# Two stages of a transformer block in one program: expert prefetch feeds the gated stage

## The chip, the core and the metric

One core of a Trainium2 chip. The metric is device time in microseconds of one launch of the kernel. Engines are named as in the profile: PE is TensorE (PEld its weight loads), ACT is ScalarE, DVE is VectorE, POOL is GpSimd, SP is SyncE; all transfers of this kernel are issued by SyncE or, where rows are gathered or scattered by index, by GpSimd.

## The reference

Attention with a score threshold gives 2304 tokens of 512 values. A router picks two of eight experts for each token; the gated stage follows on the weighted sum of the two expert outputs:

```python
for e in range(E):
    for k in range(2):
        mask = top2[:, k] == e
        h = np.maximum(x[mask] @ w1[e], 0.0)              # w1[e]: 512 x 1024
        out[mask] += top2_w[mask, k, None] * (h @ w2[e])  # w2[e]: 1024 x 512
...
a = x @ w1                                                # moe2 weights: 512 x 1024
b = x @ w2                                                # 512 x 1024
h = a * b @ w3                                            # w3: 1024 x 1024
return (h @ w_out)                                        # w_out: 1024 x 512
```

## The kernel before

`attention` and `routing` come first; `routing` also forms the product `w3 @ w_out` in `w34_dram`, finds how many units of 640 tokens there are (eight here; each unit belongs to one expert) and writes the expert of each unit into `unit_expert`, with 7 in the unused places.

Every product is made of three matmuls in fp32r: each operand is split into an upper half (`_hi`, a ScalarE copy that rounds) and a lower half (`_lo`, the difference, on VectorE or GpSimd).

`experts` loops over the units with run-time count `n`. In one round TensorE multiplies the unit's tokens by the expert's first weights (line 1094), then by the second ones, five tiles of 128 tokens (line 1106). Meanwhile SyncE loads the weights of the next unit as soon as the lower halves of the present ones are made (`load`, line 1007), ScalarE and GpSimd split the next unit's first weights (lines 1113, 1042), GpSimd gathers the next unit's tokens (line 1036) and TensorE transposes them (line 1074). This runs one unit past the last: the weights of expert 7 are loaded once more, `w1` of them is split, tokens are gathered and transposed, and nothing uses them. GpSimd scatters each finished tile to `y_dram` with an indirect DMA (line 1058) and waits for all five stores at the end of a round.

`gated` works on six chunks of 384 tokens. Its weights come in six pieces of 1 MB: the first two are loaded into `keep.raw` by SyncE at the start of `experts`, the other four are issued behind the first reloads (line 1248). ScalarE makes the upper half of each piece (line 1373), VectorE three quarters of the lower half (line 1431), GpSimd one quarter (line 1277). The first chunk's rows are reloaded from `y_dram` in six DMAs, two for each 128 tokens (line 1246); ScalarE scales the first expert's row by its gate (`scale_first`, line 1346), VectorE adds the second (`mix`, line 1392), TensorE transposes (line 1291), ScalarE and VectorE split the result (lines 1337, 1398). All this stands for chunk 0 between the first and the third piece of weights in the order of ScalarE and VectorE. A chunk then has eight column blocks `f`; a block is 24 matmuls (line 1309) for the two products, ScalarE copies the first (line 1353), VectorE multiplies (line 1412), and the product is split again (lines 1368, 1403). TensorE waits at block `f` for the gating multiply of block `f - 2`, because they share PSUM banks. Three tiles of output follow (line 1322). Chunk 0 is written out by itself, chunks 1 to 4 are a loop, the last is again by itself.

Of the kernel before, what the change touches and what calls it, by code (L numbers as in the profile page):

```python
# [10 lines left out]
ALU = mybir.AluOpType  # L11
# [575 lines left out]
def routing(nc, ps, ident, keep, x_dram, w34_dram, w1, w2):  # L587
# [5 lines left out]
    with ExitStack() as ctx:  # L593
# [73 lines left out]
        def _(sp):  # L667
# [7 lines left out]
            for w_raw, w, sem in ((keep.w1_raw, w1, keep.w1_loaded), (keep.w2_raw, w2, keep.w2_loaded)):  # L675
                e = sp.value_load(keep.unit_expert[0:1, 0:1], min_val=0, max_val=NE - 1)
                sp.dma_start(w_raw[:], w.rearrange("e (c p) n -> e p c n", p=P)[bass.ds(e, 1)].rearrange(
                    "a p c n -> p (a c) n")).then_inc(sem, 16)
# [144 lines left out]
        def _(dve):  # L823
# [106 lines left out]
            chain(v.tensor_scalar(urow[:], urow[:], float(NE - 1), None, ALU.min))  # L930
# [24 lines left out]
def gated_piece(w, n):  # L955

    return w[n % 2].rearrange("(c p) f -> p c f", p=P)[:, :, (n // 2) * (DFF // 2):(n // 2 + 1) * (DFF // 2)]

def experts(nc, ps, ident, keep, x_dram, w1, w2, y_dram, gated_w):
# [3 lines left out]
    with ExitStack() as ctx:  # L965
# [30 lines left out]

# [6 lines left out]
        def _(sp):  # L1004
            def load(u, w_raw, w_v, sem):
                e = sp.value_load(keep.unit_expert[0:1, bass.ds(u, 1)], min_val=0, max_val=NE - 1)
                sp.dma_start(w_raw[:], w_v[bass.ds(e, 1)].rearrange("a p c n -> p (a c) n")).then_inc(sem, 16)
# [4 lines left out]
            for i in range(2):  # L1012
                sp.dma_start(keep.raw[i][:], gated_piece(gated_w, i)).then_inc(keep.piece_loaded[i], 16)
# [95 lines left out]

        @block.scalar  # L1110
# [35 lines left out]

        @block.vector
# [25 lines left out]

def gated(nc, ps, ident, keep, y_dram, w1, w2, w34_dram, out):
    out_v = out.rearrange("(t p) n -> t p n", p=P)
    y_v = y_dram[0:2 * TOK, :].rearrange("(c t p) n -> c p t n", p=P, t=GT)

    with ExitStack() as ctx:
        m = Mem(nc, ctx)  # L1180
        w_hi = [m.sb(f"g_w{i}_hi", [P, DC, DFF], F32R) for i in range(2)]
        w_lo = [m.sb(f"g_w{i}_lo", [P, DC, DFF], F32R) for i in range(2)]
        w34_hi = m.sb("g_w34_hi", [P, FC, D], F32R)
        w34_lo = m.sb("g_w34_lo", [P, FC, D], F32R)
        y_rows = [m.sb(f"g_y_rows{i}", [P, GT, D]) for i in range(2)]
        xT_hi = m.sb("g_xT_hi", [P, DC, GW], F32R)
        xT_lo = m.sb("g_xT_lo", [P, DC, GW], F32R)
        a_sb = [m.sb(f"g_a_sb{i}", [P, GW]) for i in range(2)]
        g_sb = [m.sb(f"g_g_sb{i}", [P, GW]) for i in range(2)]
        gT_hi = m.sb("g_gT_hi", [P, FC, GW], F32R)  # L1190
        gT_lo = m.sb("g_gT_lo", [P, FC, GW], F32R)
        o_sb = m.sb("g_o_sb", [P, GT, D])
        gates = [m.sb(f"g_gates{i}", [P, GT]) for i in range(2)]

        w_hi_done = m.sem("g_w_hi_done")
        w_lo_dve = m.sem("g_w_lo_dve")
        w_lo_pool = m.sem("g_w_lo_pool")
        gates_ready = m.sem("g_gates_ready")
        y_first = [m.sem(f"g_y_first{t}") for t in range(GT)]
        y_loaded = [m.sem(f"g_y_loaded{i}") for i in range(2)]  # L1200
        scaled = m.sem("g_scaled")
        mixed = m.sem("g_mixed")
        xT_done = m.sem("g_xT_done")
        xT_hi_done = m.sem("g_xT_hi_done")
        xT_lo_done = m.sem("g_xT_lo_done")
        a_done = m.sem("g_a_done")
        b_done = m.sem("g_b_done")
        a_copied = m.sem("g_a_copied")
        g_done = m.sem("g_g_done")
        gT_hi_done = m.sem("g_gT_hi_done")  # L1210
        gT_lo_done = m.sem("g_gT_lo_done")
        o_done = m.sem("g_o_done")
        o_copied = m.sem("g_o_copied")
        o_stored = [m.sem(f"g_o_stored{t}") for t in range(GT)]

        block = ctx.enter_context(nc.Block())

        hc = DFF // 2
        pieces = []  # L1220
        for n in range(4):
            f = slice((n // 2) * hc, (n // 2 + 1) * hc)
            stage = keep.raw[n][:] if n < 2 else keep.w1_raw[:, 2 * (n - 2):2 * (n - 1), :].rearrange(
                "p a (b c) -> p (a b) c", c=hc)
            pieces.append((gated_piece((w1, w2), n), stage, w_hi[n % 2][:, :, f], w_lo[n % 2][:, :, f]))
        for h in range(2):
            r = slice(4 * h, 4 * h + 4)
            pieces.append((w34_dram.rearrange("(c p) n -> p c n", p=P)[:, r, :], keep.w2_raw[:, r, :],
                           w34_hi[:, r, :], w34_lo[:, r, :]))
        NP = len(pieces)  # L1230

        @block.sync
        def _(sp):
            def load_rows(c):

                for i in range(2):
                    sp.dma_start(y_rows[i][:], y_v[bass.ds(GC * i + c, 1)].rearrange("a p t n -> p (a t) n"))\
                        .then_inc(y_loaded[i], 16)

            for t in range(GT):  # L1240
                begin_at(sp, o_stored[t], 16)
            for i in range(2):
                begin_at(sp, y_loaded[i], 16)
            for t in range(GT):
                for i in range(2):
                    sp.dma_start(y_rows[i][:, t, :], y_dram[TOK * i + t * P:TOK * i + (t + 1) * P, :]).then_inc(y_first[t], 16)  # L1246
            for n in range(2, NP):
                sp.dma_start(pieces[n][1], pieces[n][0]).then_inc(keep.piece_loaded[n], 16)

            def chunk(c, last_one=False):  # L1250
                if not last_one:
                    sp.wait_ge(mixed, GT * c + GT)
                    wait_alone(sp, xT_done, GT * c + GT, keep.passed)
                    load_rows(c + 1)
                for t in range(GT):
                    sp.wait_ge(o_copied, GT * c + t + 2)
                    sp.dma_start(out_v[bass.ds(GT * c + t, 1)].rearrange("a p n -> p (a n)"), o_sb[:, t, :])\
                        .then_inc(o_stored[t], 16)

            with sp.Fori(0, GC - 1) as c:  # L1260
                chunk(c)
            chunk(GC - 1, True)
            for t in range(GT):
                sp.wait_ge(o_stored[t], 16 * GC + 16)

        @block.gpsimd
        def _(pool):
# [260 lines left out]
```

## Time and profile before

| | us |
|---|---|
| median of 3 runs | 1225.11 (1223.23 to 1225.83) |
| the profiled execution, its own time | 1225.5 |
| its span | 1223.7 |
| TensorE matmul busy | 1168.1 (95%) |
| ScalarE busy | 500.8 (41%) |
| VectorE busy | 474.1 (39%) |
| GpSimd busy | 468.2 (38%) |

The span runs from the first to the last instruction of the profiled execution; 1.8 us of its time lie around it. Times in the rows are us from the start of the span unless they are marked ns. A lower-case q behind an engine (SPq, POOLq) means its instruction queue: instructions that issue transfers or set and await semaphores.

### The profile page before, as it was taken

How to read it: one execution, taken by the hardware profiler on the slowest of the kernel's cores; microseconds unless marked ns; L12 is line 12 of the kernel's file. 1: busy time of each engine (PE TensorE's matmuls, PEld its weight loads, DVE VectorE, ACT ScalarE, POOL GpSimd, SP SyncE). 2: the span in 40 equal slices, each digit the busy share in tenths (PEclk: the TensorE clock that was granted, in tenths of full speed). 3: DMA queues.
4: the chain of work that ended last, by engine and by line, in shares of the span. 5: the costliest groups of instructions: out<-in, count | busy, mean ns of one | idle time of the engine just before them, and what ended most of it. 6: DMA issues, size and time to landing. Idle time of an engine off the chain costs nothing. (4 is left out here: it accounts for less than half of the span.)

```text
span 1223.7 us, 20519 instructions
## 1 busy us (share of the span) xinstructions
PE 1168.1 (95%) x6960; PEld 1008.5 (82%) x6960; DVE 474.1 (39%) x1005; ACT 500.8 (41%) x941; POOL 468.2 (38%) x538
## 2 busy tenths in 40 slices
PE   5999999999899799999999999999949999999998
PEld 4667677676798698999989898989738999998997
DVE  7778787777357321212112121212043131221311
ACT  4676677677450343333333333334252121222211
POOL 4766766764220444645555554545431000000000
PEclk9999999999899799999999999999969999999999
DMA  5342342330415533332423232343260201012000
GB/s 182 99 144 88 130 148 101 138 108 24 147 54 189 193 118 120 112 132 95 142 86 137 94 129 99 123 141 89 95 244 6 78 9 69 20 57 77 9 18 26
DMA packets 59347, 124.56 MB, mean 102 GB/s; under 512 B 10097, under 2 KB 18289, under 8 KB 59313
## 3 DMA queue, kind: packets, MB, share of 16 engines
q1 hardware_dynamic: 52512, 101.83, 24.3%
q0 software_dynamic: 6800, 22.29, 5.4%
q8 instruction: 20, 0.33, 0.1%
q14 instruction: 15, 0.11, 0.0%
HBM read 102.08 MB, written 22.02 MB: 101 GB/s over the span
## 5 line engine op out<-in xcount | busy, mean ns | idle before, releaser
L1042 POOL TENSOR_TENSOR e_w_lo<-k_w_raw,e_w_hi 128x512 fp32r<-128x512 f32 (+1 forms) x97 | 160.8, 1673 | 76.1 <-ACT e_w_hi L1113 75.2
L1094 PE MATMUL ps<-e_xT_hi,e_w_hi 128*128 128x320 f32 x512 | 159.1, 311 | 0.2 <-issue 0.2
L1094 PE MATMUL ps<-e_xT_lo,e_w_hi 128*128 128x320 f32 x512 | 158.9, 310 | 0.0
L1094 PE MATMUL ps<-e_xT_hi,e_w_lo 128*128 128x320 f32 x512 | 158.9, 310 | 0.0
L1167 DVE SCALAR_TENSOR_TENSOR e_hT_lo<-ps,e_hT_hi 128x320 fp32r<-128x320 f32 x128 | 63.0, 492 | 199.4 <-ACT e_hT_hi L1134 199.4
L1309 PE MATMUL ps<-g_xT_hi,g_w_hi 128*128 128x384 f32 x384 | 130.1, 339 | 4.4 <-DVE g_g_sb L1412 3.0
L502 DVE TENSOR_REDUCE neg_max<-ps 128x1 f32<-128x576 f32 x144 | 109.0, 757 | 63.2 <-PE ps L328 58.8
L1309 PE MATMUL ps<-g_xT_lo,g_w_hi 128*128 128x384 f32 x384 | 129.6, 337 | 0.0
L1309 PE MATMUL ps<-g_xT_hi,g_w_lo 128*128 128x384 f32 x384 | 129.6, 337 | 0.0
L1106 PE MATMUL ps<-e_w_hi,e_hT_hi 128*128 128x512 f32 x320 | 128.2, 401 | 0.0
L1106 PE MATMUL ps<-e_w_hi,e_hT_lo 128*128 128x512 f32 x320 | 125.0, 391 | 0.0
L1106 PE MATMUL ps<-e_w_lo,e_hT_hi 128*128 128x512 f32 x320 | 124.8, 390 | 0.0
L513 DVE SCALAR_TENSOR_TENSOR prob<-ps,thr,expo 128x576 f32<-128x576 f32 x144 | 116.1, 806 | 1.5 <-ACT expo L444 0.6
L1134 ACT ACTIVATE e_hT_hi<-ps 128x320 fp32r<-128x320 f32 x128 | 56.1, 438 | 136.2 <-PE ps L1094 136.2
L461 ACT ACTIVATE pT<-ps 128x512 f32<-128x512 f32 x144 | 86.2, 599 | 50.0 <-PE ps L352 46.0
L444 ACT ACTIVATE expo<-ps,neg_max 128x576 f32<-128x576 f32 x144 | 105.7, 735 | 0.0
L1094 PEld LDWEIGHTS ps<-e_xT_hi,e_w_hi 128*128 128x128 f32 x512 | 96.8, 189 | 0.8 <-issue 0.6
L1094 PEld LDWEIGHTS ps<-e_xT_lo,e_w_hi 128*128 128x128 f32 x512 | 96.8, 189 | 0.3
L1152 DVE TENSOR_TENSOR e_xT_lo<-ps,e_xT_hi 128x512 fp32r<-128x512 f32 x45 | 31.1, 691 | 169.5 <-ACT e_xT_hi L1117 168.7
L1094 PEld LDWEIGHTS ps<-e_xT_hi,e_w_lo 128*128 128x128 f32 x512 | 96.7, 189 | 0.0
L328 PE MATMUL ps<-k_hi,q_st 128*128 128x288 f32 x256 | 84.8, 346 | 10.2 <-DVE q_st L572 9.8
L1412 DVE TENSOR_TENSOR g_g_sb<-ps,g_a_sb 128x384 f32<-128x384 f32 x48 | 26.7, 557 | 167.9 <-PE ps L1309 167.9
(201 smaller groups left out, 2348.5 us busy)
## 6 DMA issues: line engine op xcount, KB each, us to landing
k_w_raw<-in_moe_w SPq DMA_DIRECT2D x18, 2048.0 KB, 8.4
a_q_raw<-in_q SPq DMA_DIRECT2D x15, 640.0 KB, 4.3
a_k_raw<-in_k SPq DMA_DIRECT2D x15, 576.0 KB, 5.3
g_y_rows<-y_scratch SPq DMA_DIRECT2D x10, 768.0 KB, 6.1
v_sb<-in_v SPq DMA_DIRECT2D x16, 352.0 KB, 2.8
k_raw<-x_scratch SPq DMA_DIRECT2D x18, 256.0 KB, 2.6
out<-g_o_sb SPq DMA_DIRECT2D x18, 256.0 KB, 2.1
x_scratch<-e_x_rows SPq DMA_DIRECT2D x16, 256.0 KB, 2.3
```

Source lines behind the costliest of these rows:

```text
L328: last = nc.tensor.matmul(slot(t)[:, half, :], q_st[par][:, t % 2, cols], kT[par][:, t % 2, a:b], start=(r == 0), stop=(r == 1))
L444: nc.scalar.activation(expo[(par + t) % 2][:].rearrange("p (a c) -> p a c", a=2), slot(t), ACT.Exp, bias=neg_max[:, s:s + 1], scale=1.0).t ...
L461: nc.scalar.activation(dst, src, ACT.Copy).then_inc(main_copied, 1)
L502: nc.vector.tensor_reduce(out=neg_max[:, s:s + 1], in_=slot(t), op=ALU.max, axis=mybir.AxisListType.XY, negate=True).then_inc(max_done, 1)
L513: nc.vector.scalar_tensor_tensor(out=prob[unit_slot(par, t)][:, a:a + SEQ].rearrange("p (a c) -> p a c", a=2), in0=slot(t), scalar=thr[:, ...
L1042: nc.gpsimd.tensor_tensor(lo[:, c, :], raw[:, c, :], as_f32(hi[:, c, :]), ALU.subtract).then_inc(lo_sem, 1)
L1094: last = nc.tensor.matmul(ps[:, 2 * (f % 2) + half, 0:HALF], w[:, c, f * P:(f + 1) * P], x[:, c, cols], start=(c == 0 and r == 0), stop=(c ...
L1106: last = nc.tensor.matmul(ps[:, 4 + b % 2, :], h[:, f, b * P:(b + 1) * P], w[:, f, :], start=(f == 0 and r == 0), stop=(f == FC - 1 and r ...
L1134: nc.scalar.activation(hT_hi[:, f, half * HALF:(half + 1) * HALF], ps[:, 2 * (f % 2) + half, 0:HALF], ACT.Relu).then_inc(hT_hi_done, 1)
L1152: nc.vector.tensor_tensor(xT_lo[:, :, cols], ps[:, 6 + b % 2, :].rearrange("p (c t) -> p c t", c=DC), as_f32(xT_hi[:, :, cols]), ALU.subtr ...
L1167: nc.vector.scalar_tensor_tensor(out=hT_lo[:, f, cols], in0=ps[:, 2 * (f % 2) + half, 0:HALF], scalar=0.0, in1=as_f32(hT_hi[:, f, cols]), ...
L1309: last = nc.tensor.matmul(ps[:, 2 * i + f % 2, 0:GW], w[:, k, f * P:(f + 1) * P], x[:, k, :], start=(k == 0 and r == 0), stop=(k == DC - 1 ...
```

## The change

`experts` and `gated` become one function `dense` with one Block, so no barrier stands between them. The gated weights are appended on the host to the expert weights as a ninth expert, the second product's weights rearranged to 1024 x 512; units past the last have expert 8, so the loads of the round past the last bring the gated weights into `w1_raw` and `w2_raw`, and the loop splits `w1` of them. Behind the loop ScalarE splits the second product's weights, four even slices ahead of chunk 0's rows and four odd ones behind them, with the lower halves on VectorE (even) and GpSimd (odd). The product `w34` is loaded at the start of the stage and split behind that, all its lower halves on GpSimd. The gated stage's buffers lie in expert buffers that are free by then: the reloaded rows in `w1_raw`, the split rows in `xT`, `w34_hi` and `gT_hi` in `hT`, the output in `x_rows`. SyncE waits itself for the scatters before it reloads.

```diff
             chain(v.tensor_reduce(out=urow[:], in_=uwork[:], op=ALU.add, axis=AX))
-            chain(v.tensor_scalar(urow[:], urow[:], float(NE - 1), None, ALU.min))
             v.tensor_copy(keep.unit_expert[:], urow[:])
...
-def experts(nc, ps, ident, keep, x_dram, w1, w2, y_dram, gated_w):
+def dense(nc, ps, ident, keep, x_dram, w1, w2, y_dram, w34_dram, out):
...
+        y_rows = [w1_raw[:].rearrange("p c f -> p (c f)")[:, i * GT * D:(i + 1) * GT * D].rearrange("p (t n) -> p t n", n=D)
+                  for i in range(2)]
...
+        w34_raw = [keep.raw[i][:] for i in range(2)]
+        w34_hi = hT_flat[0][:, 0:FC * D].rearrange("p (f n) -> p f n", n=D)
...
+        EVEN, ODD = range(0, FC, 2), range(1, FC, 2)
...
         @block.sync
         def _(sp):
             def load(u, w_raw, w_v, sem):
-                e = sp.value_load(keep.unit_expert[0:1, bass.ds(u, 1)], min_val=0, max_val=NE - 1)
+                e = sp.value_load(keep.unit_expert[0:1, bass.ds(u, 1)], min_val=0, max_val=NE)
                 sp.dma_start(w_raw[:], w_v[bass.ds(e, 1)].rearrange("a p c n -> p (a c) n")).then_inc(sem, 16)
...
             for i in range(2):
-                sp.dma_start(keep.raw[i][:], gated_piece(gated_w, i)).then_inc(keep.piece_loaded[i], 16)
+                sp.dma_start(w34_raw[i], w34_dram.rearrange("(c p) n -> p c n", p=P)[:, 4 * i:4 * i + 4, :])\
+                    .then_inc(keep.w34_loaded[i], 16)
+            for t in range(GT):
+                begin_at(sp, o_stored[t], 16)
+            for i in range(2):
+                begin_at(sp, y_loaded[i], 16)
...
-            for i in range(2):
-                sp.wait_ge(keep.piece_loaded[i], 16)
-            wait_alone(sp, w1_loaded, n * 16 + 16, keep.passed)
-            wait_alone(sp, w2_loaded, n * 16 + 16, keep.passed)
...
+            wait_alone(sp, w1_lo_done, DC * n + DC, keep.passed)
+            for b in range(BLK):
+                wait_alone(sp, y_stored[b], n * 16, keep.passed)
+            for t in range(GT):
+                for i in range(2):
+                    sp.dma_start(y_rows[i][:, t, :], y_dram[TOK * i + t * P:TOK * i + (t + 1) * P, :]).then_inc(y_first[t], 16)
...
         @block.gpsimd
...
             for b in range(BLK):
                 wait_alone(pool, gathered[b], n * 16 + 16, keep.passed)
-                wait_alone(pool, y_stored[b], n * 16, keep.passed)
+
+            def copy_gates(c, first=False):
+                if not first:
+                    wait_alone(pool, mixed, GT * c, keep.passed)
+                for i in range(2):
+                    nc.gpsimd.tensor_copy(gates[i][:], keep.gate[i][:, bass.ds(GT * c, GT)]).then_inc(gates_ready, 1)
+
+            copy_gates(0, True)
+            for k, c in enumerate(ODD):
+                pool.wait_ge(g_w2_hi_done, FC // 2 + k + 1)
+                nc.gpsimd.tensor_tensor(w2_lo[:, c, :], w2_raw[:, c, :], as_f32(w2_hi[:, c, :]), ALU.subtract)\
+                    .then_inc(g_w2_lo_rest, 1)
+            for c in range(FC):
+                pool.wait_ge(w34_hi_done, c + 1)
+                nc.gpsimd.tensor_tensor(w34_lo[c], w34_raw[c // 4][:, c % 4, :], as_f32(w34_hi[:, c, :]),
+                                        ALU.subtract).then_inc(w34_lo_done, 1)
+            with pool.Fori(1, GC) as c:
+                copy_gates(c)
...
         @block.tensor
...
+            def gated_w(i, k, f):
+                cols = slice(f % 4 * P, f % 4 * P + P)
+                if i == 0:
+                    return w1_hi[:, k, f * P:(f + 1) * P], w1_lo[:, k, f * P:(f + 1) * P]
+                return w2_hi[:, 2 * k + f // 4, cols], w2_lo[:, 2 * k + f // 4, cols]
+
+            def chunk(c, last_one=False, first=False):
+                pe.wait_ge(g_xT_lo_done, GT * c + GT)
+                for f in range(FC):
+                    if f >= 2:
+                        pe.wait_ge(g_done, FC * c + f)
+                    for i, sem in enumerate((a_done, b_done)):
+                        if first and i == 0 and f == 0:
+                            wait_alone(pe, w1_lo_done, DC * n + DC, keep.passed)
+                        if first and i == 1 and f == 0:
+                            pe.wait_ge(g_w2_lo_first, FC // 2)
+                        if first and i == 1 and f == 4:
+                            pe.wait_ge(g_w2_lo_rest, FC // 2)
...
+                    for f in range(FC):
+                        if t == 0:
+                            pe.wait_ge(gT_lo_done, FC * c + f + 1)
+                            if first:
+                                pe.wait_ge(w34_lo_done, f + 1)
...
         @block.scalar
...
+            def gated_w2_high(c):
+                nc.scalar.activation(w2_hi[:, c, :], w2_raw[:, c, :], ACT.Copy).then_inc(g_w2_hi_done, 1)
+
+            begin_at(act, o_copied, 1)
+            act.wait_ge(w2_loaded, 16 * n + 16)
+            for c in EVEN:
+                gated_w2_high(c)
+            for t in range(GT):
+                scale_first(0, t, True)
+                if t:
+                    gated_xT_high(0, t - 1)
+            gated_xT_high(0, GT - 1)
+            for c in ODD:
+                gated_w2_high(c)
+            for c in range(FC):
+                if c % 4 == 0:
+                    act.wait_ge(keep.w34_loaded[c // 4], 16)
+                nc.scalar.activation(w34_hi[:, c, :], w34_raw[c // 4][:, c % 4, :], ACT.Copy).then_inc(w34_hi_done, 1)
+            with act.Fori(0, GC - 1) as c:
+                chunk(c)
+            chunk(GC - 1, True)
...
         @block.vector
...
             begin_at(dve, g_done, 1)
-            for n, (_, raw, hi, lo) in enumerate(pieces):
-                if n == 1:
-                    mix(0, 0, True)
-                    for t in range(1, GT):
-                        mix(0, t, True)
-                        xT_low(0, t - 1)
-                    xT_low(0, GT - 1)
-                dve.wait_ge(w_hi_done, n + 1)
-                nc.vector.tensor_tensor(lo[:, 0:3, :], raw[:, 0:3, :], as_f32(hi[:, 0:3, :]), ALU.subtract)\
-                    .then_inc(w_lo_dve, 1)
+            for k, c in enumerate(EVEN):
+                dve.wait_ge(g_w2_hi_done, k + 1)
+                nc.vector.tensor_tensor(w2_lo[:, c, :], w2_raw[:, c, :], as_f32(w2_hi[:, c, :]), ALU.subtract)\
+                    .then_inc(g_w2_lo_first, 1)
+            for t in range(GT):
+                mix(0, t, True)
+                if t:
+                    gated_xT_low(0, t - 1)
+            gated_xT_low(0, GT - 1)
...
+    out["moe_w1"] = np.concatenate((inputs["moe_w1"], inputs["moe2_w1"][None]))
+    gated_w2 = inputs["moe2_w2"].reshape(DC, P, 2, D).transpose(0, 2, 1, 3).reshape(1, DFF, D)
+    out["moe_w2"] = np.concatenate((inputs["moe_w2"], gated_w2))
```

The rest of `gated` (`gated_x`, `gated_xT_high`, `scale_first`, `mix`, `gated_xT_low`, `g_high`, `g_low`, the chunks and their stores) moves into `dense` with the instructions it had.

## Rows read from the trace of the kernel before

**Rows 1.** The page, part 4: shares of the chain that ended last.

```profile
PE 24%; DVE 1%; DMA 0%; issue 0%; ACT 0%; SPq 0%; DVEq 0%
```

**Rows 2.** Windows A:B: length, busy us (instructions) by engine, granted clock, DMA share, GB/s.

```profile
884.20:896.60 12.40, 0.00 (x0) 0.00 (x0) 0.00 (x0) 0.60 (x1) 0.97 (x1) 0.67 0.05 21
896.60:908.80 12.20, 3.34 (x12) 2.14 (x12) 5.99 (x8) 8.30 (x9) 4.82 (x4) 0.50 0.87 305
908.80:966.60 57.80, 54.79 (x277) 51.42 (x278) 24.77 (x27) 18.54 (x28) 10.89 (x8) 0.94 0.20 72
966.60:1017.70 51.10, 51.10 (x278) 48.02 (x277) 12.16 (x22) 12.45 (x25) 0.40 (x2) 1.00 0.13 47
```

**Rows 3.** The chain in order of time: start us, us, what.

```profile
896.95 0.35 SPq L1246
...
908.09 0.69 DVE g_xT_lo L1398
...
922.01 26.84 PE ps L1309 x144
...
966.61 33.31 PE ps L1309 x192
```

**Rows 4.** Timeline of GpSimd, 832 and 886 us: start us, us, instruction.

```profile
832.00 0.19 POOL L1033 COPY e_rows<-k_slot_token 128x5 int32 x1 [3.02 <-issue]
...
885.73 0.97 POOL L1058 DMA_INDIRECT y_scratch<-e_y_sb,e_dest  x1 [4.92 <-ACT e_y_sb L1145]
```

**Rows 5.** The scatter's line 1058: all its DMAs, issue to landing.

```profile
DMA to landing us min/median/max: 2.7/2.7/6.8
```

**Rows 6.** Line 965, the barrier's instructions: duration ns, first and last start.

```profile
L965 POOLq DRAIN  x1: 6596/6596/6596, 889.8 to 889.8; - x1
```

**Rows 7.** Line 1246, the first reloads: their six DMAs, issue to landing.

```profile
DMA to landing us min/median/max: 2.6/3.9/5.4
```

**Rows 8.** Timeline of ScalarE, 900 to 926 us.

```profile
900.50 0.72 ACT L1346 ACTIVATE g_y_rows<-g_y_rows,g_gates 128x512 f32<-128x512 f32 x1
...
907.45 0.60 ACT L1337 ACTIVATE g_xT_hi<-ps 128x512 fp32r<-128x512 f32 x1 [0.73 <-PE ps L1291]
...
925.80 0.49 ACT L1353 ACTIVATE g_a_sb<-ps 128x384 f32<-128x384 f32 x1 [3.28 <-PE ps L1309]
```

**Rows 9.** Timeline of VectorE, 898 to 923 us.

```profile
898.68 1.76 DVE L1431 TENSOR_TENSOR g_w_lo<-k_raw,g_w_hi 128x1536 fp32r<-128x1536 f32 x1 [18.55 <-ACT g_w_hi L1373]
...
905.50 0.75 DVE L1392 SCALAR_TENSOR_TENSOR g_y_rows<-g_y_rows,g_gates 128x512 f32<-128x512 f32 x1
...
910.36 11.13 DVE L1431 TENSOR_TENSOR g_w_lo<-k_w_raw,g_w_hi 128x1536 fp32r<-128x1536 f32 x4
921.41 1.01 DVE L1412 TENSOR_TENSOR g_g_sb<-ps,g_a_sb 128x384 f32<-128x384 f32 x2
922.55 0.56 DVE L1403 TENSOR_TENSOR g_gT_lo<-g_g_sb,g_gT_hi 128x384 fp32r<-128x384 f32 x1
```

**Rows 10.** Timeline of TensorE, 902 to 922 us.

```profile
902.17 1.11 PE L1291 MATMUL ps<-ident,g_y_rows 128*128 128x128 f32 x4 [17.98 <-DVE g_y_rows L1392]
...
908.83 0.69 PE L1309 MATMUL ps<-g_xT_hi,g_w_hi 128*128 128x384 f32 x1 [1.41 <-DVE g_xT_lo L1398]
...
922.01 0.44 PE L1309 MATMUL ps<-g_xT_hi,g_w_hi 128*128 128x384 f32 x1 [2.98 <-DVE g_g_sb L1412]
```

**Rows 11.** Timeline of SyncE's queue, the last load of expert weights.

```profile
854.28 0.39 SPq L1007 DMA_DIRECT2D k_w_raw<-in_moe_w  x1
```

**Rows 12.** The page, part 6: issues, KB each, us to landing.

```profile
k_w_raw<-in_moe_w SPq DMA_DIRECT2D x18, 2048.0 KB, 8.4
```

**Rows 13.** Groups by shape, ScalarE and GpSimd, 826-884, then GpSimd 860-965 us.

```profile
L1113 ACT ACTIVATE e_w_hi<-k_w_raw 128x512 fp32r<-128x512 f32 x8 | 5.0, 625 | 0.0
...
L1042 POOL TENSOR_TENSOR e_w_lo<-k_w_raw,e_w_hi 128x512 fp32r<-128x512 f32 x8 | 10.2, 1295 | 4.2 <-ACT e_w_hi L1113 4.2
...
L1277 POOL TENSOR_TENSOR g_w_lo<-k_w_raw,g_w_hi 128x512 fp32r<-128x512 f32 x4 | 8.7, 2178 | 7.9 <-ACT g_w_hi L1373 7.9
```

More of the change, by code:

```diff
@@ new lines, in dense @@
+        w34_lo += [xT_flat[0][:, DC * GW + i * D:DC * GW + (i + 1) * D] for i in range(2)]
+        gates = [m.sb(f"g_gates{i}", [P, GT]) for i in range(2)]
+        g_w2_hi_done = m.sem("g_w2_hi_done")
+        g_w2_lo_first = m.sem("g_w2_lo_first")
+        g_w2_lo_rest = m.sem("g_w2_lo_rest")
+        w34_hi_done = m.sem("g_w34_hi_done")
+        w34_lo_done = m.sem("g_w34_lo_done")
+        gates_ready = m.sem("g_gates_ready")
+        y_first = [m.sem(f"g_y_first{t}") for t in range(GT)]
+        y_loaded = [m.sem(f"g_y_loaded{i}") for i in range(2)]
@@ L998, in experts @@
+        o_stored = [m.sem(f"g_o_stored{t}") for t in range(GT)]
+        EVEN, ODD = range(0, FC, 2), range(1, FC, 2)
         block = ctx.enter_context(nc.Block())
@@ L1108, in _, with gated_x @@
                     last.then_inc(down_done, 1)
+            def gated_x(c, t, first=False):
+                pe.wait_ge(mixed, GT * c + t + 1)
+                if not first:
+                    pe.wait_ge(g_xT_lo_done, GT * c + max(t - 1, 0))
+                elif t >= 2:
+                    pe.wait_ge(g_xT_lo_done, t - 1)
+                for k in range(DC):
+                    last = nc.tensor.transpose(ps[:, 6 + t % 2, k * P:(k + 1) * P],
+                                               y_rows[1][:, t, k * P:(k + 1) * P], ident[:])
+                last.then_inc(g_xT_done, 1)
@@ L1110, in _ @@
+            for t in range(GT):
+                gated_x(0, t, True)
+            chunk(0, first=True)
+            with pe.Fori(1, GC - 1) as c:
+                chunk(c)
+            chunk(GC - 1, True)
         @block.scalar
@@ new lines, in chunk @@
+            def chunk(c, last_one=False):
+                for f in range(FC):
+                    act.wait_ge(a_done, FC * c + f + 1)
+                    act.wait_ge(g_done, FC * c + max(f - 1, 0) + 1)
+                    nc.scalar.activation(a_sb[f % 2], ps[:, f % 2, 0:GW], ACT.Copy).then_inc(a_copied, 1)
+                    if f >= 1:
+                        g_high(c, f - 1)
+                    if f >= FC - GT and not last_one:
+                        scale_first(c + 1, f - (FC - GT))
+                g_high(c, FC - 1)
+                for t in range(GT):
+                    if not last_one:
+                        gated_xT_high(c + 1, t)
+                    act.wait_ge(o_done, GT * c + t + 1)
+                    act.wait_ge(o_stored[t], 16 * c + 16)
+                    nc.scalar.activation(o_sb[:, t, :], ps[:, 4 + t % 2, :], ACT.Copy).then_inc(o_copied, 1)
@@ L1459, in build @@
         keep.raw = [m.sb(f"k_raw{i}", [P, DC, DFF // 2]) for i in range(2)]
-        keep.piece_loaded = [m.sem(f"k_piece_loaded{i}") for i in range(6)]
+        keep.w34_loaded = [m.sem(f"k_w34_loaded{i}") for i in range(2)]
         keep.x_in = [keep.raw[0][:, i, :] for i in range(XB)]
@@ L1484, in build @@
                 routing(nc, ps, ident, keep, x_dram, w34_dram, a["moe_w1"], a["moe_w2"])
-            experts(nc, ps, ident, keep, x_dram, a["moe_w1"], a["moe_w2"], y_dram,
-                    (a["moe2_w1"], a["moe2_w2"]))
-        gated(nc, ps, ident, keep, y_dram, a["moe2_w1"], a["moe2_w2"], w34_dram, out)
+            dense(nc, ps, ident, keep, x_dram, a["moe_w1"], a["moe_w2"], y_dram, w34_dram, out)
 def lay_out(inputs):
```

279 lines of the change are left out of this document (81 added, 198 removed).

## Prediction

> **What bounds the kernel now.** I read the page first, part 4 for what ends last [rows 1]: 24% of the span on TensorE, all of it lines of the gated stage, then 1% for the split of the gated weights on VectorE. The chain is short because it is cut at the barrier between experts and gated stage; before it TensorE runs without a break. So the change can only matter around that seam, and I read the seam in the windows [rows 2]: 12.4 us with no matmul at all, 12.2 us with 12 transposes and the clock at 0.50 (1.2 GHz), then a first chunk of 57.8 us where a later chunk takes 51.1 us. The chain in order of time [rows 3] names the first reload of the expert rows (issued 896.95), the last lower half of chunk 0's rows (from 908.09 for 0.69; first gated matmul 908.83, [rows 10]), and a restart at 922.01. The other rows price single steps.
>
> What fills the first window: the last scatter of expert rows starts at 885.73 [rows 4] and lands 2.7 us later [rows 5], at 888.4. Then the barrier's drain on GpSimd takes 6.6 us from 889.8 [rows 6]; everybody is released behind it. The reload needs the landed rows, but not the drain.
>
> **What the change removes, adds and moves.**
>
> *The barrier.* After it SyncE itself waits for the five stores and issues the reload. The first four stores are long in; the fifth is seen at 888.4. With about 0.2 us for the wait and the first issue (an estimate: now 0.55 us lie between the drain's end at 896.4 and the first issue, with the release and five semaphore increments in them, which the change moves to the start of the stage), the first reload is issued at 888.6 instead of 896.95: **8.3 us**. Queued behind that wait on SyncE are only the reloads, which need it anyway.
>
> *Reload to first matmul.* Now 908.83 - 896.95 = 11.9 us. The reload goes out in two DMAs for each 128 tokens. Its landing took 2.6 us at the least and 3.9 in the median [rows 7]; the median has the weight loads of the old stage, issued right behind, in it. The first scaling started 900.50 [rows 8], so the first pair had landed within 3.55 us of the first issue; the lower bound is the second issue 0.4 us later (the first holds SyncE for 0.35, [rows 3]) plus 2.6, 3.0 us. I take 3.3 between the two: 891.9. Then a serial chain runs: scale 0.72, mix 0.75, transposes at the slow clock 1.11, upper half 0.60, the third scaling behind it on ScalarE 0.72, third mix 0.75, transposes 1.11, upper half 0.60, lower half 0.69 [rows 3, 8 to 10], together 7.05, and nine hand-offs of some 0.04 us as in the same chain now: 7.4. The later pairs land while this runs: six loads of 0.26 MB are 1.6 MB, 5.2 us at the 305 GB/s of the second window [rows 2] from about 889.5, so all are in by 894.7, before the third scaling at 895.2. First matmul at 899.3 to 899.4, so 10.8 us after the first issue: another **1.1 us**. Together 9.4 us (bounds 9.1 to 9.7 by the landing, and half a microsecond more either way for hand-offs).
>
> *Weights of the first product.* The extra round of the expert prefetch is there already and fetches weights nobody uses; after the change it brings gated ones, same bytes, same instructions. So nothing is added within the loop. The second product's load is issued at 854.28 and the kind takes 8.4 us [rows 11, 12]: landed by 863. The first product's upper and lower halves are made in the last expert unit, as the unused ones are now. For the second product four even slices go through ScalarE (0.625 us each, [rows 13]) from 885.7 at the latest, done 888.2, VectorE behind them done by 889: hidden in the wait for the reload, which ends 891.9. If that cover were gone they would cost about 3 us.
>
> *Odd slices and the out-projection's weights.* These are twelve 128x512 slices that move behind the last upper half on ScalarE (898.6): 12 x 0.625 = 7.5, ScalarE free at 906.1 for its chunk work, where the copy of the first product (0.49, [rows 8]) and the gating multiply (0.5, [rows 9]) follow, done by 907.2. TensorE asks for it at the third column block, 48 matmuls after its start: 899.4 + 8.3 (48 of 192 matmuls at 33.31, [rows 3]) + 1.7 for the slow start (below) = 909.4. Cover 2.2 us. GpSimd makes the twelve lower halves from 899.4: 1.30 us each alone, 2.18 with VectorE at work [rows 13], so 15.6 to 26 us, done 915 to 925.5. The odd ones are wanted at the fifth block, 899.4 + 4 x 4.16 + 1.7 + 2.1 = 919.8, and they are the first four: done by 908. The out-projection's weights are wanted at 899.4 + 33.3 + 1.7 = 934.4. Hidden, with 9 us to spare. The gates of chunk 1 are copied behind them and are wanted when ScalarE has done five blocks, about 924; at the slow end they are 2 us late, which is less than the 4 us one block gives.
>
> *Chunk 0.* Before, VectorE split six pieces of weights and came to the gating multiply late: TensorE stood 2.98 us until 922.01 [rows 10], and the clock then fell: the next 144 matmuls took 26.84 us, where 144 at the later pace of 33.31 for 192 take 24.98, so 1.9 lost. VectorE has only the four early slices now, so both go: **5.0 us** with 0.1 of pipeline refill. What is left over 51.1 in the 57.8 is 1.7: the slow start after the idle seam. That stays, for TensorE still idles from 884.2 to 893, and in the window the clock was down to 0.50 long before.
>
> *Queues elsewhere.* The two loads of 1 MB at the start of the expert stage fetch the out-projection's product instead of gated weights: same bytes, same place behind the same wait. Four loads of 1 MB behind the reload vanish. SyncE's later loads and stores keep their order. The chunks from the second on have the same instructions, 51.1 us each.
>
> **Sum.** 9.4 + 5.0 = 14.4 us. From the span 1223.7: 1209.3. The profiled execution's own time is 1225.5, so 1211.1; the median of the three runs, 1225.11, is 0.4 lower. Forecast **1211 us**.
>
> **A rule against it.** The trace shows the two engines hurting each other: VectorE's 128x1536 split took 1.76 us alone and 2.8 with GpSimd (11.13 for four, [rows 9]), GpSimd's slice 2.18 instead of 1.30. The Trainium skill, page "SBUF — State Buffer", section "SBUF: two separate sides", says that a VectorE operation with two SBUF inputs and a GpSimd operation exclude each other for the whole instruction. The trace agrees as far as it goes: VectorE's split grew by 1.08. By the page each slice on GpSimd could wait for one of VectorE's lower halves of chunk 0 (0.56, [rows 9]); an estimate is 1.86 us a slice, GpSimd done at 921.7, and the same sum, but it is the mechanism by which the change could turn over, rival 1.
>
> **Rivals.**
> 1. *GpSimd late with the out-projection (the other side).* Twelve slices on one slow engine, where before it had a quarter of the rows and VectorE three quarters. TensorE stands at the first output tile once a slice takes over (934.4 - 899.4)/12 = 2.9 us; the gain is eaten when it stands 14.4 us, at 4.1 us a slice, and at 4.5 us the time would be about 1230. For it: the sharing above. Against: with VectorE busier than it will be, the group of slices averages 2.18 [rows 13]. Chance 0.06, half of that within 0.2%, half slower.
> 2. *ScalarE late.* If its twelve slices run over by more than the 2.2 us of cover (0.8 us a slice instead of 0.625), a second stand with its slow clock stays in chunk 0, up to the old 5.0 us: 1216. Chance 0.06.
> 3. *GpSimd's 6.6 us is work, not barrier.* If it comes before the copy of the gates anyway, scaling starts at 896.7 instead of 891.9, 4.8 us later: 1216. Against: between two units GpSimd's next copy after a scatter ran at 832.00, 3.02 us behind it and behind the same waits for the stores [rows 4], with no such pause. Chance 0.06.
> 4. *The store really ends with the drain.* Then the reload still goes out near 896.6, and only chunk 0's 5 us and about 1 of the chain are gained: 1219. The same row speaks against it. Chance 0.04.
> 5. *No slow start.* If the shorter idle keeps the clock up, the 1.7 goes too and four transposes' worth of 1.1 us: 1208. Against: in the first two windows the clock averaged 0.67 and then 0.50 with TensorE idle or nearly so [rows 2]. Chance 0.04.
>
> **How the numbers follow.** The forecast holds 0.74, with its own bounds of 1209 to 1213 (landing, hand-offs, and the 0.2% or 2.5 us that the runs spread, which is also about what a measurement of this kernel can tell from no change). The range 1208 to 1217 takes in rivals 2 and 3 and part of 5; what lies outside is 1, 4 and the forecast's own tails, under 2 in 10. Faster by over 0.2%: 0.74 + 0.06 + 0.06 + 0.04 + 0.04 = 0.94; within 0.03; slower 0.03.
>
> **What the new profile would show.** Step one is right if the first reload is issued within 0.5 us of the last store's landing, some 4.4 us after the last expert matmul. Step two, if the first gated matmul comes 10 to 11.5 us after that. Step three, if chunk 0 takes about 52.8 us from first matmul to the next chunk's, with no idle TensorE over 0.5 us in it and only one stretch at the slow clock, its first. I am wrong if GpSimd pauses between its last scatter and the copy of the gates, if ScalarE comes to its first copy after 909, or if TensorE waits for a lower half of the out-projection's weights.

## Result and the profile after

After: **1214.59 us** (median of 4 runs, 1213.03 to 1215.69); before: 1224.61 (4 runs, 1223.23 to 1225.83). The ratio of the times is 0.9918, with a 95% interval of [0.9902, 0.9933]: faster by 10.0 us (8.2 to 12.0 by the interval), inside the forecast range, 3.6 us above the forecast. The profiled execution took 1213.03, its span is 1211.3.

The windows of after, with the columns of [rows 2], cut at the last expert matmul, the first transposes, the first gated matmul and the ends of chunk 0 and of chunk 1:

```profile
882.60:892.15 9.55, 0.00 (x0) 0.00 (x0) 3.25 (x5) 3.39 (x6) 1.49 (x3) 0.69 0.47 145
892.15:898.78 6.63, 3.35 (x12) 2.17 (x13) 3.49 (x5) 4.11 (x8) 0.39 (x1) 0.50 0.31 73
898.78:952.52 53.74, 53.73 (x277) 50.34 (x278) 12.86 (x22) 16.99 (x35) 15.56 (x16) 0.96 0.11 39
952.52:1003.90 51.38, 51.38 (x278) 47.99 (x277) 12.17 (x22) 12.44 (x25) 0.40 (x2) 1.00 0.13 47
```

The seam shrank from 24.6 to 16.2 us and chunk 0 from 57.8 to 53.74, with TensorE busy for 53.73 of it: the stand is gone. But a later chunk, which no step of the forecast touches, now takes 51.38 instead of 51.10.

The chain in order of time of after, through the seam (start us, us, what), answers to [rows 3 to 10]:

```profile
884.12 2.93 DMA y_scratch<-e_y_sb,e_dest
...
887.14 0.35 SPq L1075
...
889.44 4.92 DMA k_w_raw<-y_scratch
...
894.39 0.73 ACT k_w_raw L1299
...
897.83 0.70 DVE e_xT_lo L1383
898.53 0.26 issue
```

The last scatter lands at 887.05 and the first reload goes out 0.09 us behind it. Scatter to reload is 3.02 us, before 11.22. Then the chain goes through the sixth reload, not the first: it lands at 894.36, and only then can the third scaling start. ScalarE's timeline shows that all three scalings waited for their rows, the second for 1.63 us and the third for 0.35:

```profile
890.48 0.72 ACT L1299 ACTIVATE k_w_raw<-k_w_raw,g_gates 128x512 f32<-128x512 f32 x1 [5.20 <-DMA k_w_raw<-y_scratch]
892.83 0.72 ACT L1299 ACTIVATE k_w_raw<-k_w_raw,g_gates 128x512 f32<-128x512 f32 x1 [1.63 <-DMA k_w_raw<-y_scratch]
...
894.39 0.72 ACT L1299 ACTIVATE k_w_raw<-k_w_raw,g_gates 128x512 f32<-128x512 f32 x1 [0.35 <-DMA k_w_raw<-y_scratch]
```

The same chain of after through chunk 0, one tile of chunk 1 and the start of the last chunk (answers to the last two of [rows 3]), then tiles of chunk 1 and the start of the last chunk in before:

```profile
898.79 35.65 PE ps L1226 x192
...
934.87 5.60 PE ps L1240 x24
...
952.53 33.29 PE ps L1226 x192
...
986.25 5.60 PE ps L1240 x24
...
1158.05 33.28 PE ps L1226 x192
```

```profile
1000.35 5.50 PE ps L1322 x24
...
1012.23 5.47 PE ps L1322 x24
...
1170.91 33.30 PE ps L1309 x192
```

All 192 matmuls of the first two products run as one piece. In chunk 1 these take 33.29 us ([rows 3]: 33.31), so the growth of a later chunk is in its three output tiles: 24 matmuls take 5.59 to 5.60 us, where the chain of before has 5.47 to 5.50.

The timeline of GpSimd in after (start us, us, instruction), which answers to [rows 4, 6]:

```profile
884.12 1.18 POOL L1125 DMA_INDIRECT y_scratch<-e_y_sb,e_dest  x1 [4.92 <-ACT e_y_sb L1286]
887.97 0.31 POOL L1137 COPY g_gates<-k_gate 128x3 f32<-128x3 f32 x2 [2.67 <-DMA y_scratch<-e_y_sb,e_dest]
898.39 5.00 POOL L1142 TENSOR_TENSOR e_w_lo<-k_w_raw,e_w_hi 128x512 fp32r<-128x512 f32 x4 [10.11 <-ACT e_w_hi L1324]
903.34 5.04 POOL L1146 TENSOR_TENSOR e_hT_lo<-k_raw,e_hT_hi 128x512 fp32r<-128x512 f32 x4
...
913.64 0.30 POOL L1137 COPY g_gates<-k_gate 128x3 f32 x2
```

GpSimd's 2.67 us of idle time between scatter and gates end with the landing of the store; no 6.6 us stand there, and the gates are ready at 888.28, before the first scaling needs them. Twelve slices, eleven at 1.27 to 1.31 us and one at 1.63, end at 913.64, 21 us before the first output tile.

The timeline of ScalarE in after, from the last upper half of chunk 0's rows on:

```profile
897.69 2.18 ACT L1324 ACTIVATE e_w_hi<-k_w_raw 128x512 fp32r<-128x512 f32 x4
899.77 4.27 ACT L1340 ACTIVATE e_hT_hi<-k_raw 128x512 fp32r<-128x512 f32 x8
903.94 0.47 ACT L1306 ACTIVATE e_y_sb<-ps 128x384 f32<-128x384 f32 x1
```

ScalarE is ready for its first copy at 903.94, 2.2 us earlier than forecast: it began 0.9 us earlier, and twelve slices took 6.4 us instead of 7.5.

**The ledger.** Scatter to reload -8.20; reload to first matmul 11.88 to 11.65, -0.23; chunk 0 -4.04; chunks 1 to 4 together 204.30 to 205.52, +1.22, and the last 52.79 to 53.25, +0.46: together **-10.79**. The spans differ by 12.4; the rest, 1.6, lies ahead of the change. There TensorE's granted clock was at 0.50 near 320 us for 6.8 us in the profiled run of before and for 3.4 us in that of after; at half pace 3.4 us more of it cost 1.7. The spans of the four runs of after vary from 1211.3 to 1213.9 among themselves.

### The profile page after: what moved, and what is told of

The parts are those of the page before. It is cut to its first block, busy times and chain, and to the rows that moved or that the text cites. A ratio compares the mean times of both kernels' runs of the same rounds, so it can differ in the third digit from the quotient of the medians.

```text
span 1211.3 us, 20521 instructions
## 1 busy us (share of the span) xinstructions
PE 1167.8 (96%) x6960; PEld 1006.9 (83%) x6960; DVE 462.6 (38%) x1002; ACT 497.4 (41%) x951; POOL 468.0 (39%) x544
## 4 chain that ended last, share of the span: by engine, by line
PE 64%; DMA 1%; DVE 1%; ACT 0%; issue 0%; SPq 0%; POOLq 0%; DVEq 0%; ACTq 0%
PE ps L1178 19%; PE ps L1190 18%; PE ps L1226 17%; PE ps L1240 8%; PE ps L1158 2%; PE ps L1201 1%; DMA k_w_raw<-y_scratch 0%; DVE e_w_lo L1356 0%; DMA y_scratch<-e_y_sb,e_dest 0%; SPq L1075 0%; DVE e_xT_lo L1350 0%; ACT e_w_hi L1254 0%; DVE k_w_raw L1377 0%; ACT k_w_raw L1299 0%; DVE e_xT_lo L1383 0%
## 5 line engine op out<-in xcount | busy, mean ns | idle before, releaser
L1226 PE MATMUL ps<-e_xT_hi,e_w_hi 128*128 128x384 f32 x384 | 129.4, 337 | 1.6 <-DVE e_xT_lo L1383 1.6
L1226 PE MATMUL ps<-e_xT_lo,e_w_hi 128*128 128x384 f32 x384 | 129.2, 337 | 0.0
L1226 PE MATMUL ps<-e_xT_hi,e_w_lo 128*128 128x384 f32 x384 | 129.1, 336 | 0.0
L1397 DVE TENSOR_TENSOR e_y_sb<-ps,e_y_sb 128x384 f32<-128x384 f32 x48 | 26.8, 558 | 176.3 <-PE ps L1226 176.3
```

The source lines that it names most:

```text
L1226: last = nc.tensor.matmul(ps[:, 2 * i + f % 2, 0:GW], w, x[:, k, :], start=(k == 0 and r == 0), stop=(k == DC - 1 and r == 2))
```

## Experiments

Theory: the barrier's gain and chunk 0's stand are as forecast; the missing microseconds are the output tiles, slowed by the place of a buffer, and the reload, whose later landings hold up the chain to the first matmul. Rivals: the tiles are slowed by the new program itself (aliased buffers, other engines at work); the chain sets the first matmul; GpSimd's 6.6 us are work that comes back.

**1. The barrier alone.** The function stays one, its Block is cut in two at the seam (SyncE's own wait for the stores goes out):

```diff
-        block = ctx.enter_context(nc.Block())
+        first_block = ExitStack()
+        block = first_block.enter_context(nc.Block())
...
+        first_block.close()
+        block = ctx.enter_context(nc.Block())
...
-            for b in range(BLK):
-                wait_alone(sp, y_stored[b], n * 16, keep.passed)
```

> The changed kernel with its one block cut in two at the end of the expert loop, so that the barrier is back and all else (early weights, shared buffers) stays; the final waits for the stores and weight loads stand before the barrier as they did. Theory (the barrier with GpSimd's drain of 6.6 us held up the reload): first reload about 8.3 us later against the last scatter, first gated matmul as much later, chunk 0 still without a stand: 1214.6 + 8.4 = 1223. Rival (the gain is the weights' early split, the barrier is nearly free once nothing has to be loaded behind it): 1215 to 1217.

Measured 1221.58 us (1220.55 to 1223.05, 10 runs), ratio to before 0.9973 [0.9964, 0.9983]: 7.0 above after, where 8.4 was expected. The barrier's instructions in this kernel, with the columns of [rows 6], and the window of its chunk 0:

```profile
L1214 POOLq DRAIN  x1: 6596/6596/6596, 890.5 to 890.5; - x1
```

```profile
908.85:962.54 53.69, 53.69 (x277) 50.28 (x278) 13.15 (x22) 17.19 (x35) 15.78 (x16) 0.96 0.11 40
```

The drain is back with the same 6.596 us, and the reload goes out 10.9 us behind the scatter. Chunk 0 stays short without the barrier's removal: the gains are separate. No weight load is queued behind these reloads, yet reload to first matmul takes 11.56 us, so the weight loads account for at most 0.3 of the 11.88 us of before.

**2. The drain alone.** One instruction more on GpSimd ahead of the gates:

```diff
+            pool.drain()
             copy_gates(0, True)
```

> The changed kernel with one drain instruction on GpSimd between the expert loop and the copy of the first gates, no barrier. Theory (the drain itself takes its time wherever it stands behind scatters): it takes 6 to 7 us, the gates are copied that much later and the first scaling starts 4 to 5 us later: time about 1219. Rival (the 6.6 us in the barrier were something else's, such as the other engines' arrival): the drain takes under 1 us and the time stays at 1214.6.

Measured 1219.36 us (one run). GpSimd's and SyncE's timelines of this kernel, and its drain with the columns of [rows 6]:

```profile
896.91 0.31 POOL L1137 COPY g_gates<-k_gate 128x3 f32<-128x3 f32 x2 [9.30 <-issue]
```

```profile
889.45 2.73 SPq L1075 DMA_DIRECT2D k_w_raw<-y_scratch  x6
```

```profile
L1139 POOLq DRAIN  x1: 6596/6596/6596, 890.2 to 890.2; - x1
```

The reload goes out 3.02 us behind the scatter (886.43), as in after, while GpSimd stands for 9.30 us with no work in it, and the drain's own row shows 6.596 us of them. So the 6.6 us belong to the drain instruction, neither to the stores nor to work on GpSimd; only what waits for GpSimd (gates, scaling) is late.

**3. The place of one buffer.** Worked out from the order of the allocations, four bytes a number: in before the buffers of all four operands of the output tiles start at the same byte modulo 2048 of a partition. In after three of them lie in expert buffers, again level with each other, and `gT_lo`, allocated behind the 20-byte `e_dest`, lies 32 bytes off if that small table is given 32 bytes; no run shows an address. Four kernels move `gT_lo` alone. In after, 32 bytes of padding ahead of it (then 64 bytes off the others):

```diff
+        m.sb("g_pad", [P, 8])
         gT_lo = m.sb("g_gT_lo", [P, FC, GW], F32R)
```

> Only edit: 32 unused bytes ahead of the lower half of the gating product, so that it starts on a 64-byte line like the other operands of the output tiles. Theory (placement): the changed kernel's output tiles take 5.60 us instead of 5.48 because this one stationary operand lies 32 bytes off the line on which the others lie; the tile goes back to 5.48, a later chunk from 51.4 to 51.1, the span falls by 18 tiles x 0.11 = 2.0, the time to about 1212.6. Rival (sharing): the tiles are slower because two operands of one matmul now lie in one buffer; the tile stays at 5.60 and the time at 1214.6.

The same padding in the kernel before, with 32 bytes behind it as well, which puts `gT_lo` 32 bytes off:

> The kernel before, with 32 unused bytes ahead of the lower half of the gating product and 32 behind it. There all operands of the output tiles lie 32 bytes off a 64-byte line; now this one lies on it and the others don't. Theory (unequal placement costs): the output tile goes from 5.48 to about 5.60 us, the time up by 2.0 to 1226.6. Rival one (a start on a 64-byte line is never worse): tile 5.48 or less, time 1224.6. Rival two (sharing of a buffer, which this kernel doesn't have): no change either.

In after, the allocation moved ahead of `e_dest`, which puts it level with the others:

```diff
+        gT_lo = m.sb("g_gT_lo", [P, FC, GW], F32R)
         dest = m.sb("e_dest", [P, BLK], I32)
...
-        gT_lo = m.sb("g_gT_lo", [P, FC, GW], F32R)
```

> The changed kernel with one line moved: the split product's lower half gT_lo is allocated ahead of the 20-byte table of experts, so that it lies where the other three operands of the output tiles lie modulo 2048 bytes. Theory (the place of the two operands against each other sets the pace of the output tiles): 24 matmuls of a tile take 5.48 us again as in the kernel before, a later chunk 51.1 us, eighteen tiles save 2.0 us, about 1212.6. Rival (a placement gives back only the half that the padding by 32 bytes gave): tiles 5.54, 1213.5. Rival (something else of the new program slows the tiles, and the placement was chance): 5.60, 1214.6.

And 96 bytes of padding in after, which by the same reckoning puts it 128 bytes off:

> The changed kernel with 96 bytes of padding ahead of gT_lo: it then lies 32 bytes off modulo 64 no longer, as with 32 bytes of padding, but in another place modulo 256. If only the place modulo 64 matters, tiles as with 32 bytes, 5.54 us. If the other operands' place has to be met more closely, and 128 bytes is the step, 5.48; if a larger step counts, 5.50 to 5.60. Total within 1212.5 and 1214.6.

| kernel | `gT_lo` against the others, bytes | a tile, us | time, us (runs) | ratio to before |
|---|---|---|---|---|
| before | 0 | 5.47 to 5.50 | | |
| before, moved | +32 | 5.57 to 5.60 | 1227.21 (10) | 1.0017 [1.0008, 1.0027] |
| after | +32 | 5.59 to 5.60 | 1214.59 (4) | 0.9918 [0.9902, 0.9933] |
| after, padded 32 | +64 | 5.54 to 5.55 | 1213.15 (4) | 0.9907 [0.9890, 0.9923] |
| after, padded 96 | +128 | 5.56 to 5.57 | 1215.24 (1) | |
| after, moved ahead | 0 | 5.47 to 5.50 | 1211.58 (5) | 0.9901 [0.9888, 0.9915] |

Each ratio is against runs of before taken beside it. One tile from the chain of each, in the order: before moved, padded 32, padded 96, moved ahead.

```profile
1006.90 5.60 PE ps L1324 x24
```

```profile
993.04 5.54 PE ps L1241 x24
```

```profile
994.93 5.56 PE ps L1241 x24
```

```profile
992.37 5.47 PE ps L1240 x24
```

The kernel before is slowed by the same amount by padding alone, and after is cured by one moved line, though its operands still share buffers: the rivals of a slower program and of shared buffers fall. My first idea, that a multiple of 64 bytes is enough, falls too (5.54 and 5.56): of the four places tried only the level one gives the full pace. The starts of the matmuls show where it goes: in the median all 227 ns apart with the buffers level, in after 239 from the matmul with `gT_hi` to that with `gT_lo`, 233 between the two with `gT_hi`, and 228 back; before, moved has the same three.

**4. The reload.** Half of its bytes, and the first three DMAs on another queue:

```diff
-                for i in range(2):
-                    sp.dma_start(y_rows[i][:, t, :], y_dram[TOK * i + t * P:TOK * i + (t + 1) * P, :]).then_inc(y_first[t], 16)
+                sp.dma_start(y_rows[0][:, t, :], y_dram[t * P:(t + 1) * P, :]).then_inc(y_first[t], 16)
...
-                    act.wait_ge(y_first[t], 32)
+                    act.wait_ge(y_first[t], 16)
...
-                    dve.wait_ge(y_first[t], 32)
+                    dve.wait_ge(y_first[t], 16)
```

> The changed kernel in which chunk 0 reloads the first expert's rows alone, three DMAs instead of six; the second expert's rows are left out of chunk 0, whose sum then takes what lies in the buffer. Theory (the bytes and the issue of the six reloads set when the third pair is there, and with it the first gated matmul): third scaling 1.5 to 2 us earlier against the scatter than the 10.3 us it has now, set by the serial chain on ScalarE, VectorE and TensorE instead, first gated matmul 13.0 to 13.7 us behind the scatter instead of 14.7, total about 1213.5. Rival (the chain of scaling, sum, transposes and splits sets it): 14.5 or more, 1214.6.

```diff
             for t in range(GT):
-                for i in range(2):
-                    sp.dma_start(y_rows[i][:, t, :], ...)
+                sp.dma_start(y_rows[1][:, t, :], ...)
...
+            for t in range(GT):
+                nc.scalar.dma_start(y_rows[0][:, t, :], ...)
```

> The changed kernel with the first expert's three reloads issued by ScalarE's queue, beside SyncE's three. Theory after the run with three edits (bytes, not the issue, bound the reload): third scaling 10 to 10.3 us behind the scatter, first gated matmul 14.5 to 14.8 us behind it, total 1214.6 within 1. Rival (the serial issue of 0.38 us for each DMA counts): 0.5 to 1 us earlier.

The chain of the kernel with half the bytes, from the scatter to the first matmul:

```profile
885.91 2.94 DMA y_scratch<-e_y_sb,e_dest
...
888.94 2.67 DMA k_w_raw<-y_scratch
...
891.63 0.73 ACT k_w_raw L1298
...
898.39 0.70 DVE e_xT_lo L1382
```

```profile
899.32 0.66 PE L1225 MATMUL ps<-e_xT_hi,e_w_hi 128*128 128x384 f32 x1 [1.60 <-DVE e_xT_lo L1382]
```

The chain now leaves the DMA at the first landing and runs through the engines from there, as the forecast had it: first matmul 13.41 us behind the scatter instead of 14.67 (total 1212.82, one run). The third scaling comes 9.04 us behind the scatter instead of 10.27, so 1.2 us earlier and not 1.5 to 2. The 1.27 us have two parts. The first scaling starts 5.72 us behind the scatter instead of 6.36, because one landing is enough for it: 0.65. From there to the first matmul it takes 7.69 us instead of 8.31, because no later landing holds up the chain: 0.62.

The first and third scaling of the kernel with two queues (scatter at 886.34):

```profile
893.22 0.72 ACT L1298 ACTIVATE k_w_raw<-k_w_raw,g_gates 128x512 f32<-128x512 f32 x1 [5.72 <-DMA k_w_raw<-y_scratch]
...
896.55 0.71 ACT L1298 ACTIVATE k_w_raw<-k_w_raw,g_gates 128x512 f32<-128x512 f32 x1
```

The third scaling no longer waits for its rows, but the first one starts 6.89 us behind the scatter instead of 6.36: what the second queue gives the last pair, the first pair loses. The first matmul comes after 14.58 us (1215.54, one run), 0.1 better. A second queue is no gain; what the serial issue costs by itself this run does not separate.

**5. The clock in the seam.** Useless matmuls on TensorE, into a PSUM bank that is free there:

```diff
+            def keep_busy(count):
+                for _ in range(count):
+                    nc.tensor.matmul(ps[:, 0, :], w1_hi[:, 0, 0:P], w1_hi[:, 0, 0:512], start=True, stop=True)
+            wait_alone(pe, w1_lo_done, DC * n + DC, keep.passed)
+            keep_busy(42)
-            for t in range(GT):
+            for t, count in enumerate((6, 4, 6)):
                 gated_x(0, t, True)
+                keep_busy(count)
```

> The changed kernel with useless matmuls on TensorE in the seam: 42 of 128x512 behind the last expert matmul (some 9.5 us at the full clock), and 6, 4 and 6 around chunk 0's three groups of transposes. Theory (the slow start of chunk 0 and the slow transposes come from TensorE's idle seam): granted clock near 1.0 in the seam, a group of four transposes 0.45 us instead of 1.1, no slow stretch at the start of chunk 0 (2.3 us): first gated matmul about 0.7 to 1.3 us earlier or no later, 3 us in all, about 1211.6. Rival (the useless matmuls stand in the way of the transposes, or the clock falls in the idle between the groups anyway): 1214.6 or more.

Measured 1210.99 us (1209.88 to 1212.65, 4 runs), ratio 0.9895 [0.9879, 0.9912]. The windows of this kernel, seam and chunk 0:

```profile
882.09:897.73 15.64, 15.16 (x71) 11.73 (x70) 6.69 (x10) 7.42 (x13) 1.76 (x4) 1.00 0.35 119
897.73:949.21 51.48, 51.48 (x276) 48.09 (x277) 13.02 (x22) 17.12 (x35) 16.04 (x16) 1.00 0.12 41
```

Granted clock 1.00 throughout (2.4 GHz; before and after have 0.50 ahead of chunk 0). Chunk 0 takes 51.48 instead of 53.74 us; scatter to first matmul takes 13.94 instead of 14.67: 3.0 us together (the medians differ by 3.6).

**6. The parts together.** Experiments 3 (moved ahead) and 5, with and without the second queue:

> The changed kernel with three edits: gT_lo where the other operands lie, the useless matmuls in the seam, and the first expert's three reloads issued by ScalarE's queue while SyncE issues the second expert's. If the parts add up: 2.0 us for the tiles, 3.0 for the clock, and about 0.5 because the third pair of rows lands some 1 us earlier: about 1209, against 1214.6. If the reload is bounded by its bytes and not by its issue, the last part gives nothing: 1209.6. If the useless matmuls cost what they give: 1212.

> The changed kernel with two edits: gT_lo where the other operands of the output tiles lie, and the useless matmuls that keep TensorE's clock at its full level in the seam; all reloads on SyncE. If the two parts add up, 2.0 and 3.1 us: 1209.0 or somewhat less, as the run with three edits (1208.4), which would say that the third edit is worth nothing. If the second queue was worth its 0.5: 1208.9 to 1209.5.

With it 1208.39 us (1207.89 to 1209.58, 4 runs), ratio 0.9868 [0.9853, 0.9883]; without it **1209.17** (1208.97 to 1210.38, 4 runs), ratio 0.9869 [0.9851, 0.9886]: the second queue is worth nothing that can be measured, and either beats both kernels. The windows of the simpler one, seam and chunk 0:

```profile
883.48:898.98 15.50, 15.01 (x71) 11.56 (x69) 6.69 (x10) 7.33 (x13) 1.68 (x4) 1.00 0.37 120
899.06:950.18 51.12, 51.12 (x277) 48.09 (x278) 13.09 (x22) 17.11 (x35) 16.06 (x16) 1.00 0.11 42
```

Chunk 0 now costs what a later chunk of before costs (51.1).

## Why the prediction was right, and where it was off

**The range: right, partly by luck.** 1214.59 lies outside the bounds that the forecast gave itself, 1209 to 1213. It lies in the range because that was widened for rivals 2 and 3, and neither happened; terms that were put too low or at nothing filled the room.

**The barrier: right.** Forecast 8.3, measured 8.20; the first reload left 0.09 us behind the store's landing and 4.55 us behind the last expert matmul (forecast 4.4). Experiment 1 gives 7.9 us between scatter and reload back, 7.0 in the time; experiment 2 shows that the 6.6 us are the drain's own. Rivals 3 and 4 fall.

**Reload to first matmul: mechanism wrong, 0.9 us.** Forecast 1.1, measured 0.23: 11.65 us instead of 10.8, just over the 10 to 11.5 named as its sign. The first landing was priced well: the first scaling came 3.34 us after the first issue (forecast 3.3). The step that failed: "all are in by 894.7, before the third scaling", that is 6.1 us after the first issue. They landed 7.2 us after it, and the second and third scalings waited, which cost 0.62 us (experiment 4). The 305 GB/s I used was the rate of a window in which weight loads kept the queues full; six DMAs of 256 KB with nothing behind them did not reach it: 1.57 MB from the first issue to the last landing is 218 GB/s. Another 0.2 us stands right in front of the first matmul: the chain of after has 0.26 us of issue there (898.53), where hand-offs were put at 0.04. The change lets TensorE wait at that place for the weights as well (`w1_lo_done`, a count known only at run time); in experiment 1 that wait is gone, and the same place shows 0.04:

```profile
908.81 0.04 issue
```

The serial chain itself was well priced: with half the bytes it is the limit, and it takes 7.69 us from the first scaling (forecast 7.4), most of the difference being that wait.

**Chunk 0: right mechanism, 5.0 forecast, 4.04 measured.** No stand, one slow stretch, its first. The slow start cost 2.36 (35.65 us for 192 matmuls instead of 33.29), not 1.7. The first 5 us of chunk 0 in before and in after, with the columns of [rows 2]:

```profile
908.83:913.83 5.00, 5.00 (x19) 5.00 (x20) 5.00 (x3) 3.99 (x3) 3.43 (x2) 0.65 1.04 387
```

```profile
898.79:903.79 5.00, 5.00 (x17) 5.00 (x18) 0.00 (x0) 5.00 (x11) 5.00 (x5) 0.54 0.83 308
```

A granted clock of 0.65 over 5 us is a loss of 1.75 us against the full one, 0.54 one of 2.3. So 1.7 was right for before, and the error was to carry it over: in after the clock stayed at its lower level (1.2 GHz) longer. With the barrier back the slow start costs 2.29 (35.58 us), so it isn't the length of the seam; why the clock rises later than in before stays open. The rest, 0.30, is the tiles.

**"The chunks from the second on have the same instructions, 51.1 us each": the missed term.** Same instructions, other addresses: +0.11 us a tile, 18 tiles, 2.0 us with chunk 0's, of which 1.68 fall behind chunk 0. The change was costed as aliasing buffers for nothing. It is the largest part of the miss: 14.4 forecast, 10.8 measured, of the 3.6 missing 2.0 from the tiles, 0.87 from the reload, 0.66 from the slow start and 0.1 from the barrier.

**What was hidden, was.** Odd slices, `w34` and its lower halves kept no one waiting: GpSimd was done 1.4 us before the early end of its forecast. ScalarE (rival 2) came to its first copy 2.2 us earlier than reckoned. Rival 1 did not happen, but its mechanism shows. The one lower half of the gating product that VectorE made beside GpSimd's slices took 1.25 us; the next one, after GpSimd's last slice, took 0.55:

```profile
910.05 1.25 DVE L1388 TENSOR_TENSOR g_gT_lo<-e_y_sb,e_hT_lo 128x384 fp32r<-128x384 f32 x1
...
914.20 0.55 DVE L1388 TENSOR_TENSOR g_gT_lo<-e_y_sb,e_hT_lo 128x384 fp32r<-128x384 f32 x1
```

The slice beside it is the one of 1.63 us; nobody waited for either. The prediction also read one row too simply: VectorE's split of 1.76 us at 898.68 [rows 9] was not alone. GpSimd's two slices of before started 0.05 us behind it and took 2.25 us each, against 1.30, so there GpSimd paid:

```profile
898.73 4.51 POOL L1277 TENSOR_TENSOR g_w_lo<-k_raw,g_w_hi 128x512 fp32r<-128x512 f32 x2 [1.74 <-ACT g_w_hi L1373]
```

Rival 5 didn't happen by itself; experiment 5 made it happen and found 3.0 us, close to the 2.8 it was priced at, though in other parts: 2.26 in chunk 0 (priced 1.7) and 0.73 ahead of it (1.1).

## What to carry to other kernels

A barrier's price is read from its own instructions: look for a drain and for what the released engines really needed, and let the one consumer wait for the data itself. When buffers are moved or aliased, compare where the operands of the matmuls lie against each other, and try those of one accumulation at the same place; a line of allocation order was worth 2 us here. A seam that can't be closed may be worth keeping TensorE at work through, if a PSUM bank is free.

## What the runs showed that I had not expected

- The pace of matmuls of 128x512 depended on the place of their operands against each other: 5.47 to 5.50 us for 24 when the buffers are level modulo 2048 bytes, 5.60 with 32 bytes between them, 5.54 with 64, 5.56 with 128. The mechanism isn't settled; other distances and the products of 384 columns (33.28 to 33.31 in chunks 1 to 5 everywhere) were not tried apart.
- A drain on GpSimd behind indirect scatters that had landed took 6.596 us in both kernels with the barrier and in the one with the drain alone, to the nanosecond. No run has such a drain without scatters ahead of it, so whether they are its cause stays open.
- Useless work made the kernel faster: 58 matmuls that compute nothing gave 3.0 us.
